# Attention values in a fused block: v's 64 columns held still, turned probabilities moving

## What was changed

`values` swaps its operands. Before, a head's turned probabilities (128 columns) were the loaded operand and v's 64 columns moved, and the result stood tokens by columns. Now v's 64 columns are loaded, the 128 columns of turned probabilities move, and the result stands columns by tokens: the even head of a pair in PSUM partitions 0 to 63, the odd one in 64 to 127, and the two heads alternate. ScalarE copies the tile's finished result to its place in `x` (`copy_out`), TensorE turns it back with four transposes into the bank that it came from (`turn_back`), and `finish_tile` scales it from there, as before. `finish_tile` of tile 3 moves from step 16 to step 17.

```diff
                 if pair == 0:
                     pe.wait_ge(v_loaded[n % 3], 16 * (n // 3 + 1))
-                    last = n - 2 if n < CT else n - 1
+                    last = n - 2 if n <= CT else n - 1
...
                 m = 1 if i == 0 else 2
-                for a in range(2):
-                    h = 2 * pair + a
-                    for j in range(2 - m, 2):
-                        tile = n - 1 + j
-                        mm = pe.matmul(ps[:, o_bank(n), h * D:(h + 1) * D], probsT[:, g % 2, 2 * a + j, :],
-                                       vt[:, tile % 3, h * D:(h + 1) * D], start=j == 2 - m, stop=j == 1)
+                for j in range(2 - m, 2):
+                    tile = n - 1 + j
+                    for a in range(2):
+                        h = 2 * pair + a
+                        mm = pe.matmul(ps[a * D:(a + 1) * D, o_bank(n), pair * P:(pair + 1) * P],
+                                       vt[:, tile % 3, h * D:(h + 1) * D], probsT[:, g % 2, 2 * a + j, :],
+                                       start=j == 2 - m, stop=j == 1)
                 mm.then_inc(pv_done, 1)
+
+            def turn_back(n):
+                pe.wait_ge(o_copied, n + 1)
+                for a in range(PAIRS):
+                    cols = slice(a * P, (a + 1) * P)
+                    mm = pe.transpose(ps[:, o_bank(n), cols], x[:, n, cols], ident[:])
+                mm.then_inc(o_turned, 1)
...
                 scores(g + 1)
+                if g == PAIRS * CT + 1:
+                    turn_back(CT - 1)
...
                 extra(g)
+                if g % PAIRS == 1 and PAIRS < g < PAIRS * CT:
+                    turn_back(g // PAIRS - 1)
...
                 outward1(r - 1, range(CT // 2))
+                if g % PAIRS == 0 and g <= STEPS:
+                    turn_back(g // PAIRS - 1)
                 if g + 1 < STEPS:
                     scores(g + 1)
...
+            def copy_out(n):
+                act.wait_ge(pv_done, PAIRS * (n + 1))
+                nc.scalar.copy(x[:, n, :], ps[:, o_bank(n), :]).then_inc(o_copied, 1)
...
                 copy_turned(g)
+                if g == PAIRS * CT:
+                    copy_out(CT - 1)
                 exponents(g + 1)
+                if g % PAIRS == 0 and 0 < g < PAIRS * CT:
+                    copy_out(g // PAIRS - 1)
...
                 relu_hi(r)
+                if r and g % PAIRS == 0 and g <= STEPS:
+                    copy_out(g // PAIRS - 1)
...
             def finish_tile(n):
-                dve.wait_ge(pv_done, PAIRS * (n + 1))
+                dve.wait_ge(o_turned, n + 1)
...
-                    if g == PAIRS * (n + 1) + (2 if n < CT - 1 else 0):
+                    if g == PAIRS * (n + 1) + (2 if n < CT - 1 else 1):
                         finish_tile(n)
```

More of the change, by code:

```diff
@@ L242, in build @@
         recip_ready = sem("recip_ready")
+        o_copied = sem("o_copied")
+        o_turned = sem("o_turned")
         x_ready = sem("x_ready")
```

## The program it belongs to

```python
# attention, per batch and head; S = 768, D = 64
scores = q @ k.T / sqrt(D) - slope[h] * dist        # kept: key < n_global, or 0 <= rel < n_local
a = exp(scores - max); a = a / (a.sum(-1) + 1e-09)
attn = a @ v                                        # the product that is changed
# MLPs, C = 512
x = attn with the heads side by side: (B, S, H * D)
x = x + relu(layernorm(x) @ w_ch1) @ w_ch2          # 2048 hidden
u = x + token_mlp(x)                                # 768 -> 256 -> 768
out = u + relu(u @ w_ch1b) @ w_ch2b                 # 1536 hidden
```

## The kernel as it stood

| | |
|---|---|
| median of 3 executions | 612.72 us (610.7 to 613.57) |
| the profiled execution | 613.63 us, span 611.8 us |
| TensorE matmul busy | 597.5 us, 98% of the span |
| VectorE, ScalarE, GpSimd busy | 291.9, 243.8, 250.5 us |
| chain that ended last | PE 90%, DVE 4%, ACT 2%, issue 2% |
| values product (L751) on that chain | 4% |

### Profiler output for the unedited kernel

One profiled execution on the slowest core, in us unless ns is written; L12 is line 12 of the kernel. 1 busy time (PEld: TensorE's weight loads), 2 busy tenths in 40 slices (PEclk: granted clock), 3 DMA queues, 4 the chain that ended last, 5 costly groups with the idle time before them and its releaser, 6 DMA issues.

```text
span 611.8 us, 8533 instructions
## 1 busy us (share of the span) xinstructions
PE 597.5 (98%) x2994; PEld 505.2 (83%) x2994; DVE 291.9 (48%) x701; ACT 243.8 (40%) x537; POOL 250.5 (41%) x246
## 2 busy tenths in 40 slices
PE   8799899999999999989999999999999999999997
PEld 7798788888888888878888887878888888888886
DVE  5589579667879896543221116561221212221112
ACT  3677585565657665424544346211111111111010
POOL 6545387667586776446666776100000000000000
PEclk9899999999999999999999999999999999999999
DMA  6654447475554532323454553000000100010001
GB/s 143 151 133 106 105 108 178 99 185 117 129 152 107 126 100 82 86 74 112 148 155 142 140 144 108 1 1 1 1 0 1 69 0 0 0 69 1 0 1 69
DMA packets 99163, 51.11 MB, mean 84 GB/s; under 512 B 53684, under 2 KB 89012, under 8 KB 99124
## 3 DMA queue, kind: packets, MB, share of 16 engines
q1 hardware_dynamic: 98080, 50.35, 31.7%
q10 hardware_dynamic: 1044, 0.26, 0.2%
HBM read 47.45 MB, written 6.29 MB: 88 GB/s over the span
## 4 chain that ended last, share of the span: by engine, by line
PE 90%; DVE 4%; ACT 2%; issue 2%; DMA 1%; POOL 1%; ACTq 0%; DVEq 0%
PE ps L653 27%; PE ps L655 26%; PE ps L654 26%; PE ps L751 4%; PE ps L716 2%; ACT probs L1035 1%; PE ps L729 1%; DMA k_raw<-in_k 1%; PE ps L884 1%; PE ps L675 1%; DVE probs L1286 1%; POOL w_lo_a L574 1%; DMA stage<-in_moe_w_ch 1%; ACT qT_hi L996 1%; PE ps L790 1%
## 5 line engine op out<-in xcount | busy, mean ns | idle before, releaser
L574 POOL TENSOR_TENSOR w_lo_a<-stage,w_hi_a 128x512 fp32r<-128x512 f32 x94 | 125.0, 1350 | 29.9 <-ACT w_hi_a L986 29.2
L653 PE MATMUL ps<-xT_hi,w_hi_a 128*128 128x512 f32 (+1 forms) x240 | 93.7, 391 | 2.8 <-DVE hT_lo L1400 1.7
L1512 DVE SCALAR_TENSOR_TENSOR hT_lo<-ps,hT_hi 128x512 fp32r<-128x512 f32 x36 | 24.9, 692 | 149.0 <-ACT hT_hi L1149 149.0
L655 PE MATMUL ps<-xT_hi,w_lo_a 128*128 128x512 f32 (+1 forms) x240 | 93.4, 389 | 0.0
L654 PE MATMUL ps<-xT_lo,w_hi_a 128*128 128x512 f32 (+1 forms) x240 | 93.4, 389 | 0.0
L653 PE MATMUL ps<-w_hi_a,hT_hi 128*128 128x512 f32 x232 | 92.9, 400 | 0.0
L655 PE MATMUL ps<-w_hi_a,hT_lo 128*128 128x512 f32 x232 | 90.6, 391 | 0.0
L654 PE MATMUL ps<-w_lo_a,hT_hi 128*128 128x512 f32 x232 | 90.6, 390 | 0.0
L1149 ACT ACTIVATE hT_hi<-ps 128x512 fp32r<-128x512 f32 x36 | 21.5, 598 | 170.3 <-PE ps L655 170.3
L1304 DVE STREAM_TRANSPOSE probsT<-probs 32x256 f32<-32x256 f32 (+1 forms) x212 | 70.5, 333 | 8.4 <-ACT probs L1035 5.6
L1035 ACT ACTIVATE probs<-probs,neg_max 128x256 f32<-128x256 f32 (+1 forms) x96 | 46.4, 485 | 38.3 <-DVE neg_max L1286 38.3
(11 more groups left out here) (132 smaller groups left out, 1000.9 us busy)
## 6 DMA issues: line engine op xcount, KB each, us to landing
stage<-in_moe_w_ch SPq DMA_DIRECT2D x120, 256.0 KB, 2.9
vt<-in_v SPq DMA_DIRECT2D x12, 256.0 KB, 3.4
q_blk<-q_laid SPq DMA_DIRECT2D x12, 256.0 KB, 4.0
out<-x SPq DMA_DIRECT2D x12, 256.0 KB, 2.1
q_raw<-in_q SPq DMA_DIRECT2D x6, 256.0 KB, 3.2
q_laid<-in_q SPq DMA_DIRECT2D x48, 32.0 KB, 2.6
k_laid<-in_k SPq DMA_DIRECT2D x48, 32.0 KB, 2.7
xc<-k_laid SPq DMA_DIRECT2D x12, 128.0 KB, 3.1
```

Of the source, the lines that this page charges most:

```text
L574: nc.gpsimd.tensor_tensor(w_lo(u), stage[:, u % 3, :], w_hi(u).bitcast(F32), ALU.subtract).then_inc(split, 1)
L653: pe.matmul(dst, a_hi, b_hi, start=first, stop=False)
L655: return pe.matmul(dst, a_lo, b_hi, start=False, stop=last)
L1512: V.scalar_tensor_tensor(hT_lo[:, f % 2, :], ps[:, H2_BANK + f % 2, :], 0.0, hT_hi[:, f % 2, :].bitcast(F32), ALU.max, ALU.subtract).then_ ...
```

## Measured

The edit cost 0.58% of the run time.

The changed kernel took 615.52 us (median of 10, 613.32 to 618.28), the kernel before 612.17 us (median of 10, 610.7 to 613.57). The ratio is 1.0058, 95% interval 1.004 to 1.0076: slower by 3.4 us.

A forecast was written before the change was run, and what follows sets the result against it. TensorE's issue was taken to bound 67.5 to 270 us, a chain between TensorE, VectorE and ScalarE the steps before. -11.4 + 3.5 + 2.5 + 1.5 = about -4 us gave 609 us, range 602 to 620.

The forecast's parts named there:

- the price of the chain in the full stretch: From 67.5 to 270 us TensorE is never short of work, so only its issue counts; no cost for later results.
- the copy: ScalarE's copy of a tile's result, 0.6 us, should mostly fit in the first half of outward1, 1.4 us.
- a longer chain in the steps alone: Steps before 67.5 us: copies, four turnings and tile 3's later finish add 1 to 2 us.
- Side by side: Two heads' values products overlap in different array halves, 106 ns a pair; held somewhat likelier than not.
- The gain: 216 values products from 67.5 to 270 us save 53 ns each, up to 11.4 us, if both halves overlap.
- the change of form: Entering and leaving the half-wide form may drain the array: 0.1 to 0.2 us for some 15 groups, 2 to 3 us.
- The transposes: Turning back 8 tiles from 67.5 to 270 us, 0.35 to about 0.5 us each, costs 3 to 4 us.
- The way to the other side: Halves don't overlap, products stay at 106 ns; turning back, drains and longer chain give 619 us; slower by over 0.5%: 0.32.

## Looking back

### Why the prediction was wrong

- **The main cause.** The change is slower because the values' result now goes by a copy, four transposes and a later scaling before VectorE may go on. That longer chain costs 6.5 us, about 1.8 either way: with the swap and with the eight groups of transposes in the full stretch, but with nothing waiting for them, the kernel took 608.68 us, 3.1 us less than before; with the real chain it took 615.52 us, 3.4 us more. The largest single piece stands at 271 us. VectorE waited 5.09 us for the turned tile, and the low half of the hidden activations (`hT_lo`), whose input was ready, was queued behind finish and centering. TensorE waited 2.86 us for it, where it had waited 1.70, and then ran 3.5 us at a granted clock of 0.52, nearly all of them at 1.2 GHz, which cost 1.6 us more. With that one instruction ahead of the finish, and all else of the change kept, the kernel took 611.89 us, 0.8 us less than before and 4.1 us better than the change as it was. Of these 4.1 us the change had caused about 2.8 by the traces; the rest is the wait that the kernel before has too.
- **The step that failed** is the price of the chain in the full stretch, which was put at nothing. The prediction said that the copy "has the first half of outward1 to hide in, 1.4 us, and should mostly fit", and gave 1 to 2 us for a longer chain in the steps alone only, 1.5 in the sum. The whole chain measured 6.5 us, 2.2 of it in the steps alone (613.86 us without the turnings there, about 1.6 either way), which is near the forecast, so some 4.3 in the full stretch. The copy did fit in five of the eight turnings; in three TensorE waited for it, 1.7 us in all, 1.17 of them in one round where ScalarE came to it late, behind two exponents that had waited for VectorE. What had been left out is what stands behind the finish in VectorE's queue: TensorE's wait for `hT_lo` at 272 us, 1.70 us in the kernel before, directly behind the finish that the change delays.
- **Side by side: right.** It held that products in two halves of the array's columns would overlap, and that one after the other they would cost what the old ones did. Eight further instructions of a group took 0.89 us before, 0.44 us in two halves and 0.87 us with both heads in one half, which is 111, 55 and 109 ns each; with both heads in one half the whole kernel took 617.34 us. The Trainium skill, TensorEngine Tiling (Array Packing), Key Properties, says that different tiles can load and multiply in parallel; the traces agree, at 55 against 109 ns an instruction.
- **The gain: the pace right, the change of form too cheap.** Forecast were 11.4 us less 2 to 3 for entering and leaving the half-wide form, about 9. The swap by itself measured 7.5 us (604.28 us). The pace gives more than was forecast, 216 x 57 ns = 12.3 us by an estimate from the starts. But each of the 15 groups costs about 0.32 us for going in and out, where 0.1 to 0.2 was guessed: 4.8 us in place of 2.5. Only 0.09 us of it show as a longer matmul ahead of the group. The Trainium skill, TensorEngine Tiling (Array Packing), Key Properties, says that changing the tiling mode drains TensorE and gives no price; a fixed cost for each group is in keeping with it, but no run here shows that it is a drain.
- **The transposes: somewhat low.** Forecast were 3 to 4 us for eight turnings; with the swap, transposes that wait for nothing added 4.4 us, about 2.3 either way, and by the trace 3.5.
- **The sum.** With the measured terms it is -12.3 + 4.8 + 4.4 + 6.5 = +3.4 us, in place of -11.4 + 2.5 + 3.5 + 1.5 = about -4: 5.0 us of the miss are the chain, 2.3 the change of form, 0.9 the transposes, and the pace made it 0.9 smaller. The way to the other side that was named, halves that don't overlap, is not what happened.
- **What stays open.** Copy and turning with the old products cost 8.1 us (619.87 us), but 10.9 us on top of the swap. Part of the 2.7 us between is time that the swap saved and that turned into a wait: in the round at 208 to 217 us the way to the turning took 7.19 us in the changed kernel and 6.58 with the old, longer products. The rest was not isolated. The kernel before with `hT_lo` taken ahead of the finish was not run either, so what the change is worth with both kernels in that order is not shown.

### What to carry to other kernels

When a change puts steps between a product and its reader, price the wait of everything that stands behind that reader in its engine's queue, above all what the full engine waits for already: a wait of 1.7 us in the profile is a chain with no slack. Here the way to that reader grew by 1.2 us, and the full engine's wait by 1.16. Test the gain and the added chain apart; here the swap was worth 7.5 us, the transposes that it needs cost 4.4, and the place of one instruction on another engine 4.1. If such a change is to be kept, first move ahead of the delayed reader whatever doesn't need it, in the kernel before as well, so that the two are compared fairly. And read a pace from two groups of different length: 1.03 us for 16 instructions looks like 64 ns each and is 55 ns each with a fixed cost on top.

### What the runs showed of the hardware

- fp32 products with 64 loaded columns and 128 moving ones took 109 ns an instruction in one half of the array's columns and 55 ns when neighbours alternated halves (each from eight further instructions of a group). In the old form, 128 loaded and 64 moving, it was 111 ns. So with no overlap the swapped form has the old pace.
- A group of such half-wide products between full-wide ones costs about 0.32 us more against its pace than a full-wide group does, in groups of 8 and of 16 alike. With both heads in one half it is much the same: 1.89 us for 16 instructions and 0.09 on the matmul ahead are 0.24 us above 16 x 109 ns, where the old form's 1.70 us were 0.08 below 16 x 111 ns. That kernel was 5.6 us slower than the one before.
- A wait of 2.86 us of TensorE was followed by 3.5 us at a granted clock of 0.52; in the trace of the kernel before, a wait of 1.70 us at the same place was not followed by any fall. The Trainium skill, TensorE: Matmul & The Clock Gate, Part 1, tells of two levels, 1.2 GHz after idleness and 2.4 GHz when busy; the matmul pace of 0.43 us against 0.23 agrees. Of ten executions of the changed kernel the two with the mean clock at 0.997 took 615.11 and 613.32 us, and the other eight 615.35 to 618.28. So the clock is not the whole loss: these two executions, whose mean clock is that of most executions of the kernel before, are still 1.2 and 2.9 us above the 612.17 us of the kernel before.
